# VectorE's order at the end of a slot: the next tokens' transposes, the second masks, the second state sum and the sum of squares

### What does this kernel compute?

```python
k_n = k / (norm(k) + 1e-6)
for t in range(S):                       # attention, for every head
    y[t] = q[t] @ state
    state += beta[t] * outer(k_n[t], v[t] - state.T @ k_n[t])
p = domain_probs / (domain_probs.sum(-1) + 1e-9)
x = sum(p[:, e] * (relu(x @ w1[e]) @ w2[e]) for e in range(4))
out = (sigmoid(x @ w_gate) * (x @ w_val)) @ w_out
```

### What does the change do?

On VectorE the state sum becomes a step of its own, `sum`, and the sum of squares becomes `lengths`; the other engines have no such steps and keep their order. TensorE still has `s`, ScalarE still `square`.
- `sum` 0 stays where `s` 0 was. `sum` 1 moves from the end of slot w to slot w + 1, behind both halves of `l0`.
- both transposes of `first` move from the end of the slot to the place behind `sum` 0, which is ahead of the masks of `product_q` 1.
- `lengths` moves from ahead of `l1` to behind both halves of `l1`.

```diff
@@ slot
             def r(step, o):
-                if w > 0 and not (step == "s" and w == NW - 1):
+                if w > 0 and not (step in ("s", "sum") and w == NW - 1):
                     rec(step, w - 1, 1 - p, o)
...
             both("l0")
+            if w > 1:
+                rec("sum", w - 2, p, 1)
             r("u0", 0)
             moe("weigh", m - 1, 0)
             n("square")
             down(m - 1, 1, 0, 1)
             both("l1")
+            n("lengths")
             r("u0", 1)
...
             pre("product_q", w, p, 0)
             r("s", 0)
+            r("sum", 0)
+            n("first", 0)
+            n("first", 1)
             down(m, 0, 2, 3)
             pre("product_q", w, p, 1)
             r("s", 1)
-            n("first", 0)
-            n("first", 1)
@@ run
-            for step, which in (("square", None), ("norm", None), ("unit", 0), ("unit", 1),
+            for step, which in (("square", None), ("lengths", None), ("norm", None), ("unit", 0), ("unit", 1),
@@ VectorE, rec
-                    if step == "s":
+                    if step == "sum":
                         dve.wait_ge(ds_rdy, 2 * w + o + 1)
@@ VectorE, pre
-                    if step == "square":
+                    if step == "lengths":
                         dve.wait_ge(ksq_done, w + 1)
```

### What does the profiler show before the change?

How to read it: one execution, slowest core, us unless ns; L and a number is a source line. 1 busy time by engine, 2 the same in 40 slices (tenths; PEclk the granted TensorE clock), 3 DMA queues, 4 the chain that set the end, 5 groups by cost and what they waited for, 6 DMA issues and landing times. The chain is left out here.

```text
span 1711.1 us, 36213 instructions
## 1 busy us (share of the span) xinstructions
PE 1642.4 (96%) x15206; PEld 1464.8 (86%) x15206; DVE 654.5 (38%) x1193; ACT 436.8 (26%) x852; POOL 279.9 (16%) x404
## 2 busy tenths in 40 slices
PE   5999999999997999999999999999989999999999
PEld 4788888888886999999999999999978888888887
DVE  5777667776642332222222222222253222222221
ACT  3333333333332212211121111111143222222222
POOL 4654444444410210300003000000000000000000
PEclk9889889888899999999999999999999999999999
DMA  6335434333217523112211111211031000000000
GB/s 137 64 85 131 96 89 107 88 89 89 58 57 240 185 99 123 37 38 74 111 38 50 62 37 65 74 38 37 0 105 34 20 17 3 19 0 18 0 19 19
DMA packets 171736, 113.31 MB, mean 66 GB/s; under 512 B 82224, under 2 KB 151216, under 8 KB 171600
## 3 DMA queue, kind: packets, MB, share of 16 engines
q1 hardware_dynamic: 171600, 111.33, 22.2%
HBM read 92.43 MB, written 18.87 MB: 65 GB/s over the span
## 5 line engine op out<-in xcount | busy, mean ns | idle before, releaser
L1171 DVE SCALAR_TENSOR_TENSOR hl<-ebank,hh 128x512 fp32r<-128x512 f32 x168 | 116.4, 693 | 497.1 <-ACT hh L1134 497.1
L1134 ACT ACTIVATE hh<-ebank 128x512 fp32r<-128x512 f32 x168 | 100.7, 599 | 577.5 <-PE ebank L1202 577.5
L1202 PE MATMUL ebank<-w2h,hh 128*128 128x384 f32 x672 | 226.3, 337 | 0.0
L1200 PE MATMUL ebank<-w2l,hh 128*128 128x384 f32 x672 | 226.1, 336 | 0.0
L1201 PE MATMUL ebank<-w2h,hl 128*128 128x384 f32 x672 | 225.5, 336 | 0.0
L1200 PEld LDWEIGHTS ebank<-w2l,hh 128*128 128x128 f32 x672 | 126.2, 188 | 6.5
L1201 PEld LDWEIGHTS ebank<-w2h,hl 128*128 128x128 f32 x672 | 126.2, 188 | 6.1
L1396 DVE TENSOR_TENSOR prod<-gbank,gate 128x512 f32<-128x512 f32 x72 | 49.7, 690 | 208.4 <-ACT gate L1343 208.4
L1202 PEld LDWEIGHTS ebank<-w2h,hh 128*128 128x128 f32 x672 | 126.1, 188 | 0.0
L1321 POOL COPY stage<-acc 128x1536 f32 (+1 forms) x5 | 7.4, 1475 | 600.7 <-POOLq L1060 323.6
L1200 PE MATMUL ebank<-room,w1h 128*128 128x512 f32 x252 | 98.6, 391 | 4.3 <-DVE w1l L1158 4.3
(11 more groups left out here) (173 smaller groups left out, 3341.6 us busy)
## 6 DMA issues: line engine op xcount, KB each, us to landing
room<-x_hi SPq DMA_DIRECT2D x12, 768.0 KB, 4.3
room<-x_lo SPq DMA_DIRECT2D x12, 768.0 KB, 5.8
xh<-x_hi SPq DMA_DIRECT2D x12, 768.0 KB, 4.3
xl<-x_lo SPq DMA_DIRECT2D x12, 768.0 KB, 5.9
brep<-in_beta SPq DMA_DIRECT2D x24, 256.0 KB, 5.7
k_raw<-in_k SPq DMA_DIRECT2D x12, 384.0 KB, 4.0
v_raw<-in_v SPq DMA_DIRECT2D x12, 384.0 KB, 6.3
q<-in_q SPq DMA_DIRECT2D x12, 384.0 KB, 6.1
```

The costliest lines, as they stand in the source:

```text
L1134: nc.scalar.activation(hs[i][0][:, :], bank[i][:, :], ACT.Relu).then_inc(hh_done, 1)
L1171: nc.vector.scalar_tensor_tensor(out=hs[i][1][:, :], in0=bank[i][:, :], scalar=0.0, in1=hs[i][0][:, :].bitcast(F32), op0=ALU.max, op1=ALU. ...
L1200: mm(dst, stat[0], mov[1], start=first, stop=False)
L1202: return mm(dst, stat[0], mov[0], start=False, stop=last)
```

### How fast was the old version?

| | us |
|---|---|
| median of 3 runs | 1719.73 |
| lowest and highest | 1716.40, 1721.63 |
| the profiled execution | 1712.86 |
| its span, first to last instruction | 1711.07 |
| TensorE busy | 1642.4 |
| VectorE busy | 654.5 |
| ScalarE busy | 436.8 |
| GpSimd busy | 279.9 |

### Did it help?

Faster: a run takes 3.2% less time than it did.

| | before | after |
|---|---|---|
| median, us | 1720.68 (4 runs) | 1665.40 (4 runs, 1664.51 to 1667.05) |
| the profiled execution, us | 1712.86 | 1665.69 |
| its span, us | 1711.07 | 1663.9 |

The ratio is 0.968, 95% interval 0.965 to 0.971: 55 us faster, forecast were 50.

A forecast was written before the change was run, and what follows sets the result against it. TensorE, busy 96% of the span, bounds the kernel; 17.8 (gaps) + 30.2 (clock) - 1.8 (new waits) = 46.2 us takes 1712.86 to 1666.7, plus 3.4 to the median gives 1670 us, range 1656 to 1692.

The forecast's parts named there:

- The gaps: At nine slot starts TensorE's 1.98 us wait for VectorE's transposes goes, 17.8 us in all.
- The first two changes: At the first two slot changes GpSimd is late: gain 0, bounded by +1.3 us and -4 us each.
- The clock: TensorE's falls to half clock after the slot-start gaps go: 81.5 us at half clock, giving back 30.2 us.
- a gap between large matmuls leaves the clock at 1.00: From 501 to 505 us a gap between large matmuls caused no fall, so a gap alone is not enough.
- The price of 0.37 us per us at half clock: Cost of one us of TensorE at half clock, from two slots doing the same work: 0.37 us.
- New waits: TensorE waiting for VectorE's later work within a slot: 0.2 us per slot, 1.8 us in all.
- 2 us to spare: x tiles for the first up step land at about 262, wanted at 264.1, so 2 us spare.
- From the profiled execution to the median: Half of the 6.9 us between profiled execution and median also goes: 1666.7 + 3.4 = 1670 us.
- A: Clock falls all the same from thin slot-start work: 1704 us if all stay (0.08), 1689 if half (0.07).
- B: A new TensorE wait, for VectorE or x tiles, takes the gap's place: 1683 us, chance 0.08.
- C: Transposes wait for GpSimd with the masks behind them at every slot change: slower, 1734 us, chance 0.04.
- D: Nothing happens because another semaphore at the first level comes late too; chance 0.03.

The follow-up runs named there:

- the one of 1677.85 us: Profiled execution of the unaltered changed kernel, rerun beside a kernel with more gaps filled; that rerun's median was 1668.5 us (1665.6 to 1677.9).
- The filled kernel: The kernel before with 14 matmuls without use on TensorE in the gap ahead of each slot's first level: 1693.5 us, ratio 0.984.
- gaps of 0.79 us: The changed kernel with TensorE's first level of a slot also waiting for VectorE's second masks of the slot before: 1692.6 us.

### Why was the prediction right, and where it was off?

- **The gaps (17.8 us).** Right. Nine went; the masks were not delayed.
- **The first two changes (0, with -4 as the other end).** About right: the second halves wait 1.72 and 2.25 us for GpSimd. The fall in slot 2 is shorter (clock 0.96 in the window above), which with the gap of slot 3 makes most of the 5.2 us up to slot 3. That was luck of this execution: in the one of 1677.85 us the fall at 96 us is as long as before.
- **The clock (30.2 us).** Right in cause and in size. Slots 3 to 10 were to take 8 x 35.4 = 283.2 us and took 284.4. The filled kernel shows the cause, together with the falls that come back with gaps of 0.79 us. One step on the way to it was wrong: that a gap between large matmuls leaves the clock at 1.00 was read from one gap in one execution, and the same gap is followed by half clock in eight of 13. The forecast did not need it, since the change leaves no gap in these slots. The price of 0.37 us per us at half clock has a second witness: over 16 runs of the kernel before, from 1714.95 us at a mean clock of 0.966 to 1726.54 us at 0.959, the line through time against half-clock time rises by 0.38 us per us; with the 15 later runs of it the slope is 0.40.
- **New waits (0.2 us per slot).** Right in size, wrong in kind. VectorE's spare time held, if smaller than counted: in the slot shown its transposes end 0.5 us before the second level and 0.6 before the third, where the prediction had 0.8 and 0.9. The losses from 130 to 440 us are stalls without a named releaser (L794, 2.7 us) and x tiles that came 1.0 us late once, in slot 8, where I had counted 2 us to spare. But the spare time was nearly used up: the two pieces left in their places cost some 10 us.
- **The attention's end.** Not foreseen. The second wait for x tiles is longer (4.34 us against 3.37; the first is 2.25 against 2.23), and from it to the start of the experts there are 10 us at half clock where before there were 3. Of the 3.8 us counted for slot 11 and the rest, 2.0 came.
- **From the profiled execution to the median.** The sum, 1666.7, met its own counterpart, 1665.69, within 1 us. That close a match is luck: up to slot 3 it gained 3 us more than counted and from slot 11 on 2 us less, and executions of the changed kernel range from 1664.5 to 1677.9 us. The step to the median was off by 4.6: I let half of the 6.9 us between 1712.86 and the median stay. All went, and that difference was half-clock time as far as the records tell: by the mean clocks the runs of before at the median have some 20 us more of it than the profiled one.
- **The rivals.** A fell (the filled kernel). B is real in the variant with the transposes alone, at 10 us and not 13. C happened as described where it was made to, at 31.5 to 35 us above the changed kernel, but as a case slower than before it was mispriced: it had TensorE start its first level as late as before, where half of it starts early. D fell with the first timeline.

### What carries over to other kernels?

Look at what stands in a helper engine's queue ahead of the one result that the bounding engine waits for, and move the result first; then check that what was moved back still fits in the spare time, all pieces together and not one by one. Where a short wait of TensorE lies between small matmuls, count the half-clock time that follows it: here it was worth more than the gap. Do not take a gap for harmless because the clock held behind it in one trace. If the wait can't go, matmuls without use in it bring back much of that part (27 us here, where the prediction had counted 30 for the clock).

### What was unexpected of the hardware?

Gaps of 0.79 us ahead of small matmuls were enough for 4.5 us at half clock per slot, while 0.35 us cost nothing in the execution profiled. One and the same gap of 2.2 to 2.4 us, ahead of the x tiles' products in the attention's tail, left the clock at 1.00 in five executions and was followed by 3 to 17 us at half clock in eight. The changed kernel itself shows both (1.00 and 0.59 over the next 20 us). While 1.5 MB of weights are loaded, TensorE stood for 1.6 to 2.4 us in the middle of a group of matmuls in some executions and not in others, with no releaser in the profile.
